# Second experts: rows gathered one block further ahead, copied by ScalarE, turned by VectorE in 32x32 squares

**Profiler page.** How to read it: one execution, slowest core, us unless ns; L and a number is a source line. 1 busy time by engine, 2 the same in 40 slices (tenths; PEclk the granted TensorE clock), 3 DMA queues, 4 the chain that set the end, 5 groups by cost and what they waited for, 6 DMA issues and landing times. The chain is left out here.

```text
span 2363.0 us, 51858 instructions
## 1 busy us (share of the span) xinstructions
PE 2250.3 (95%) x18040; PEld 2120.8 (90%) x18041; DVE 1374.1 (58%) x3360; ACT 822.8 (35%) x2027; POOL 977.7 (41%) x1060
## 2 busy tenths in 40 slices
PE   8983899999999999999999889999999999999999
PEld 7882789888898988889898779999999999999998
DVE  7987777777867787686645443433343333333333
ACT  4540324242332424233333223333333333333333
POOL 6871224333333433333323353545353535335333
PEclk9995799999999999999999989999999999999999
DMA  8984121121212112121221131212121211211111
GB/s 267 328 305 161 49 70 45 38 73 36 75 43 64 50 41 72 37 73 42 80 76 43 46 109 45 72 48 80 42 80 44 80 45 52 71 45 43 41 46 41
DMA packets 86191, 182.95 MB, mean 77 GB/s; under 512 B 14318, under 2 KB 50929, under 8 KB 86066
## 3 DMA queue, kind: packets, MB, share of 16 engines
q0 software_dynamic: 31872, 85.58, 11.7%
q1 hardware_dynamic: 40722, 82.34, 10.5%
q10 hardware_dynamic: 13472, 13.37, 1.6%
HBM read 118.94 MB, written 64.13 MB: 77 GB/s over the span
## 5 line engine op out<-in xcount | busy, mean ns | idle before, releaser
L1931 DVE SCALAR_TENSOR_TENSOR m_hl<-m_hP,m_hh 128x256 fp32r<-128x256 f32 x664 | 281.8, 424 | 519.3 <-ACT m_hh L1891 519.3
L1891 ACT ACTIVATE m_hh<-m_hP 128x256 fp32r<-128x256 f32 x664 | 255.7, 385 | 501.2 <-PE m_hP L1844 500.8
L1170 ACT ACTIVATE m_hh<-m_hP 128x512 fp32r<-128x512 f32 (+1 forms) x320 | 189.9, 594 | 599.6 <-PE m_hP L1032 598.4
L887 POOL DMA_INDIRECT y_rows<-spare,m_dest x164 | 176.9, 1078 | 522.0 <-DVE m_dest L1517 416.2
L1477 DVE SCALAR_TENSOR_TENSOR m_hl<-m_hP,m_hh 128x512 fp32r<-128x512 f32 (+1 forms) x320 | 218.2, 682 | 272.7 <-ACT m_hh L1170 269.1
L877 POOL DMA_INDIRECT spare<-h_rows,m_idx x164 | 196.4, 1198 | 56.7 <-issue 37.5
L1783 POOL DMA_INDIRECT xg<-y_rows,m_idx x168 | 165.7, 987 | 101.5 <-POOL m_idx L1779 70.6
L1794 POOL DMA_INDIRECT out_dram<-m_rows,m_dest x166 | 166.7, 1004 | 50.6 <-issue 50.6
L1779 POOL COPY m_idx<-rows_i 128x2 int32 (+1 forms) x84 | 15.5, 185 | 389.8 <-ACT m_meta L1895 361.1
L1844 PE MATMUL m_hP<-xh,w_0h 128*128 128x256 f32 x656 | 131.8, 282 | 6.5 <-issue 6.5
L1855 PE MATMUL m_yP<-w_1h,m_hh 128*128 128x256 f32 x672 | 137.3, 286 | 0.0
(11 more groups left out here) (314 smaller groups left out, 5701.7 us busy)
## 6 DMA issues: line engine op xcount, KB each, us to landing
spare<-in_moe_w_dram SPq DMA_DIRECT2D x32, 1024.0 KB, 6.9
f_in<-in_f_logit_dram SPq DMA_DIRECT2D x39, 512.0 KB, 5.8
x_in<-in_x_dram SPq DMA_DIRECT2D x39, 512.0 KB, 5.1
h_rows<-rows ACTq DMA_DIRECT2D x25, 512.0 KB, 5.8
h_rows<-spare SPq DMA_DIRECT2D x14, 512.0 KB, 6.2
xg<-y_rows,m_idx POOLq DMA_INDIRECT x168
out_dram<-m_rows,m_dest POOLq DMA_INDIRECT x166, 2.4
spare<-h_rows,m_idx POOLq DMA_INDIRECT x164
```

Of the source, the lines that this page charges most:

```text
L887: pool.indirect_dma_start(dst[:, :], bass.IndirectOffsetOnAxis(ap=dest[:, k:k + 1].bitcast(U32), axis=0), rows[(i - 1) % 2][:, k, 0:ROW].b ...
L1170: act.activation(hh[f % 2][:, tokens(i)], hP[f % 2][:, tokens(i)], ACT.Relu).then_inc(hh_ready, 1)
L1891: act.activation(hh[f % AHEAD][:], hP[f % AHEAD], ACT.Relu).then_inc(hh_ready, 1)
L1931: dve.scalar_tensor_tensor(out=hl[f % AHEAD][:], in0=hP[f % AHEAD], scalar=0.0, in1=hh[f % AHEAD][:].bitcast(F32), op0=ALU.max, op1=ALU.su ...
```

**Starting point.**

| what | value |
|---|---|
| time, median of 3 | 2360.68 us (2358.7 to 2362.45) |
| the profiled execution's own time | 2364.76 us |
| its span | 2363.0 us, 51858 instructions |
| busy share of the span | PE 95%, DVE 58%, ACT 35%, POOL 41% |
| from 1500 to 1700 us, in the second experts: busy of 200 us | PE 198.21, DVE 78.66, ACT 72.33, POOL 99.91 |
| granted clock there | 1.00 |
| TensorE's wait for gathered rows ahead of the transposes at L1834 | 3.8 us in all, 3 times |
| TensorE's transposes at L1834 | 332 |

**Reference program.**

```python
def _moe2_ref(x, w_gate, w1, w2):
    logits = x @ w_gate                       # x: 20224 x 256
    expert_idx = np.argmax(logits, axis=1)
    ...                                       # softmax
    gate_w = probs[np.arange(N), expert_idx]
    for e in range(E):
        mask = expert_idx == e
        h = np.maximum(x[mask] @ w1[e], 0.0)  # 256 -> 1024
        out[mask] = gate_w[mask, None] * (h @ w2[e])   # 1024 -> 256
```

**Change tried.** The four transposes on TensorE and their PSUM tiles are gone. The rows of block i+2 are gathered while block i is computed; ScalarE copies them from `xg` to `xr` once they have landed, at the end of block i, which frees `xg`. During the next block VectorE turns `xr` into `xT` in 16 instructions, each of which transposes the 32x32 squares at one place of all four 128x128 tiles; two or three of them stand behind each of the first seven `low` steps. `xh` and `xl` are then made from `xT`. Both halves of `yP` are now scaled by ScalarE. Before the first block, ScalarE waits for the rows of block 1 and copies them.

```diff
@@ -1772,8 +1776,9 @@
         @block.gpsimd
         def _(pool):
             def gather(i):
-                pool.wait_ge(x_turned, DH * i)
                 pool.wait_ge(meta_kept, i)
+                if not (isinstance(i, int) and i == 1):
+                    pool.wait_ge(moved_off, i - 1)
                 pool.wait_ge(gathered, 16 * T2 * i)
                 alone(pool, passed)
                 pool.tensor_copy(idx[:], c.rows_i[:, bass.ds(i * T2, T2)]).then_inc(idx_ready, 1)
@@ -1800,11 +1805,12 @@
                 if not first:
                     pool.wait_ge(scattered, 16 * T2 * (i - 1))
                 pool.sem_inc(rows_free, 1)
-                gather(i + 1)
+                gather(i + 2)
                 scatter_before(i)
 
             pool.sem_inc(split, 4)
             gather(1)
+            gather(2)
             for e in range(E):
                 first, end = blocks_of(pool, e)
 
@@ -1823,24 +1829,20 @@
                     with pool.Fori(second, after) as i:
                         pass_on(i)
             total_blocks = all_blocks(pool)
-            pool.wait_ge(gathered, 16 * T2 * (total_blocks + 2))
+            pool.wait_ge(gathered, 16 * T2 * (total_blocks + 3))
             pool.wait_ge(scattered, 16 * T2 * total_blocks)
 
         @block.tensor
         def _(pe):
-            def bring_half(i, d):
-
-                for k in range(T2):
-                    t = pe.transpose(tP[d][:, k * P:(k + 1) * P], xg[:, k, d * P:(d + 1) * P], c.ident[:])
-                t.then_inc(x_turned, 1)
-
             def up(i, b, f):
 
                 pe.wait_ge(hl_ready, FC * i + f + 1)
                 if f == 0:
-                    pe.wait_ge(xl_ready, DH * i + DH)
+                    pe.wait_ge(xh_ready, DH * i + DH)
                 terms = [(s, x, d) for s, x in ((0, xh), (1, xh), (0, xl)) for d in range(DH)]
                 for q, (s, x, d) in enumerate(terms):
+                    if f == 0 and q == 2 * DH:
+                        pe.wait_ge(xl_ready, DH * i + DH)
                     mm = pe.matmul(hP[f % AHEAD], c.w1_s[b][s][:, d, f * P:(f + 1) * P], x[:, d, :],
                                    start=(q == 0), stop=(q == len(terms) - 1))
                 mm.then_inc(h_made, 1)
@@ -1863,14 +1865,10 @@
                 for f in range(lag, FC):
                     down(i, b, f - lag)
                     up(i, b, f)
-                pe.wait_ge(gathered, 16 * T2 * (i + 2))
-                for d in range(DH):
-                    bring_half(i + 1, d)
                 for f in range(FC - lag, FC):
                     down(i, b, f)
 
             pe.sem_inc(h_used, AHEAD)
-            pe.sem_inc(x_turned, DH)
             with pe.Fori(0, E // 2) as pair:
                 for b in range(2):
                     e = 2 * pair + b
@@ -1882,8 +1880,8 @@
         @block.scalar
         def _(act):
             def high_half(i, d):
-                act.wait_ge(x_turned, DH * i + d + 1)
-                act.copy(xh[:, d, :], tP[d]).then_inc(xh_ready, 1)
+                act.wait_ge(x_turned, i)
+                act.copy(xh[:, d, :], xT[:, d, :]).then_inc(xh_ready, 1)
 
             def relu(i, f):
                 act.wait_ge(h_made, FC * i + f + 1)
@@ -1893,6 +1891,11 @@
             def keep_meta(i):
                 act.wait_ge(gathered, 16 * T2 * (i + 1))
                 act.copy(meta[:, bass.ds((i + 1) * T2, T2), :], xg[:, :, D:ROW]).then_inc(meta_kept, 1)
+
+            def move_off(i):
+                if not (isinstance(i, int) and i == 1):
+                    act.wait_ge(x_turned, i - 1)
+                act.copy(xr[:], xg[:, :, 0:D]).then_inc(moved_off, 1)
 
             def gates(i):
                 act.wait_ge(meta_kept, i + 1)
@@ -1905,9 +1908,13 @@
                 act.wait_ge(gate_ready, i + 1)
                 act.wait_ge(h_used, FC * (i + 1) + AHEAD)
                 act.activation(rows[:, 0, :], yP[0], ACT.Copy, scale=gate[:, 0:1]).then_inc(rows_a, 1)
+                act.activation(rows[:, 1, :], yP[1], ACT.Copy, scale=gate[:, 1:2]).then_inc(rows_b, 1)
 
             act.sem_inc(rows_a, 1)
+            act.sem_inc(rows_b, 1)
             keep_meta(0)
+            keep_meta(1)
+            move_off(1)
             act.sem_inc(xh_ready, DH)
             total_blocks = all_blocks(act)
             with act.Fori(0, total_blocks) as i:
@@ -1915,16 +1922,30 @@
                     relu(i, f)
                     if f == 4:
                         gates(i)
-                keep_meta(i + 1)
                 for d in range(DH):
                     high_half(i + 1, d)
+                keep_meta(i + 2)
+                move_off(i + 2)
                 hand(i)
 
         @block.vector
         def _(dve):
+            def turn(i, squares):
+                if squares.start == 0:
+                    dve.wait_ge(moved_off, i)
+                for n in squares:
+                    b, a = divmod(n, P // SQ)
+                    into, at = slice(b * SQ, (b + 1) * SQ), slice(a * SQ, (a + 1) * SQ)
+                    tokens_of = xT[into, :, :].rearrange("p d (k q) -> p k d q", k=T2)[:, :, :, at]
+                    rows_of = xr[at, :, :].rearrange("p k (d q) -> p k d q", d=DH)[:, :, :, into]
+                    t = dve.transpose(tokens_of, rows_of)
+                if squares.stop == len(SQUARES):
+                    t.then_inc(x_turned, 1)
+
             def low_half(i, d):
+                dve.wait_ge(x_turned, i)
                 dve.wait_ge(xh_ready, DH * i + d + 1)
-                dve.tensor_tensor(xl[:, d, :], tP[d], xh[:, d, :].bitcast(F32), ALU.subtract).then_inc(xl_ready, 1)
+                dve.tensor_tensor(xl[:, d, :], xT[:, d, :], xh[:, d, :].bitcast(F32), ALU.subtract).then_inc(xl_ready, 1)
 
             def low(i, f):
                 dve.wait_ge(hh_ready, FC * i + f + 1)
@@ -1939,22 +1960,17 @@
                 dve.tensor_tensor(dest[:], meta[:, here, 0:1].rearrange("p k o -> p (k o)"), c.skip[:, here],
                                   ALU.add).then_inc(dest_ready, 1)
 
-            def hand(i):
-                dve.wait_ge(gate_ready, i + 1)
-                dve.wait_ge(h_used, FC * (i + 1) + AHEAD)
-                dve.tensor_scalar(rows[:, 1, :], yP[1], gate[:, 1:2], None, ALU.mult).then_inc(rows_b, 1)
-
-            dve.sem_inc(rows_b, 1)
             dve.sem_inc(hl_ready, AHEAD)
             dve.sem_inc(xl_ready, DH)
             total_blocks = all_blocks(dve)
             with dve.Fori(0, total_blocks) as i:
                 for f in range(FC):
                     low(i, f)
+                    if f < FC - 1:
+                        turn(i + 1, SQUARES[f * len(SQUARES) // (FC - 1):(f + 1) * len(SQUARES) // (FC - 1)])
                 for d in range(DH):
                     low_half(i + 1, d)
                 destinations(i)
-                hand(i)
 
 
 def hgrn_moe_moe(nc, x, f_logit, lower_bound, moe_w_gate, moe_w1, moe_w2, moe2_w_gate, moe2_w1, moe2_w2, out):
```

More of the change, by code:

```diff
@@ L51 @@
 B2 = N // C2 + E
-COLS2 = (B2 + 2) * T2
+COLS2 = (B2 + 3) * T2
 ROW = D + 2
@@ L70 @@
 GROUP = 20
+SQ = 32
+SQUARES = range((P // SQ) ** 2)
 TILES = SLOTS // P
@@ L1729, in experts_top1 @@
         rows = sb("rows", [P, T2, D])
-        meta = sb("meta", [P, (B2 + 2) * T2, 2])
+        meta = sb("meta", [P, (B2 + 3) * T2, 2])
         gate = sb("gate", [P, T2])
@@ L1734, in experts_top1 @@
         yP = [ps(f"yP{k}", [P, CH])[:, 0:D] for k in range(T2)]
-        tP = [ps(f"tP{d}", [P, CH])[:, 0:C2] for d in range(DH)]
         passed = sem("passed")
@@ L1739, in experts_top1 @@
         idx_ready = sem("idx_ready")
+        xr = sb("xr", [P, T2, D])
+        xT = sb("xT", [P, DH, C2])
         gathered = c.xg2_gathered
@@ L1750, in experts_top1 @@
         meta_kept = sem("meta_kept")
+        moved_off = sem("moved_off")
         gate_ready = sem("gate_ready")
```

**Outcome.** Run time went down by 0.59%.

| | before | changed |
|---|---|---|
| median | 2362.31 us (2358.7 to 2369.0, 8 runs) | 2349.91 us (2344.83 to 2355.81, 8 runs) |
| ratio to before | | 0.9941, 95% interval 0.9924 to 0.9958 |
| span of the profiled execution | 2363.0 us | 2349.6 us |

What follows compares the result with a forecast made beforehand. TensorE was taken to set the time, busy 198.21 of 200 us. 2360.7 - 40 + 3 + 1.5 + 3, and 2 for the short path, gave 2330 us, 8 times in 10 between 2320 and 2349 us.

Steps and rivals of the forecast that it cites:

- The transposes cost 0.44 us in each of 83 blocks: TensorE's four transposes a block stand in the chain that ended last; over 83 blocks their removal saves 36.5 us.
- the waits for rows: Waits for gathered rows, 3.8 us in all, claimed to go with the transposes: 40 us removed together.
- The ground given: From 1500 to 1700 us, the chain that ended last runs through TensorE's matmuls and transposes alone; TensorE busy 198.21 of 200 us.
- VectorE has room: VectorE's 16 added instructions take 4 to 4.8 us a block, and with its present 4.3 us fit into 11.3 us.
- The rival that it would set the pace at 0.5 us: VectorE needs 12.3 us a block, kernel ends at 2410 us; slower by over 0.2% was given 0.13.
- The changes of expert may give back 3 us: Where the kernel changes expert, 3 us of the saving may be lost again.
- the short path's 2 us: Allowance of 2 us in the sum for ScalarE's second scaling, ahead of the first relu and low half.
- A later start of the gather: A later-freed gather tile costs nothing on GpSimd, which waited 361 us of the stage for ScalarE, 4.3 us a block.
- The second scaling costs up to 0.1 us a block: ScalarE's added 0.47 us scaling moves first relu and low half by about 0.24 us; at worst 8 us in all.
- ScalarE's wait for block 1 costs 3 us: Once, at the start, ScalarE waits for block 1 ahead of the first relu, some 3 us.
- The last scatter behind one more gather costs 1.5 us: Once, at the end, the last scatter stands behind one more gather, 1.5 us.

**Why the prediction was wrong.**

The direction and the steady block were right, the size was not: 2330 us were forecast in a range from 2320 to 2349, and 2349.9 were measured. The main cause is that removing the four transposes was worth 31.8 us and not 40 (measured in the traces by leaving them out of the kernel before), and that 19.3 us of it, not 9.5, were spent again at places where the kernel is not steady: 9.5 us between the first and the last block, mostly where a low half computed from SBUF ran beside GpSimd's weight splits, 5.3 us at the start and 4.5 us at the end.

- **The transposes cost 0.44 us in each of 83 blocks, and with the waits for rows 40 us would go.** In a steady block that held: 11.73 us became 11.30. At the seven changes of expert it didn't. TensorE's pauses there were 4.8 us in all with transposes and 7.8 without, so some 3 us of the 36 had been under cover. The 3.8 us of waits for rows didn't go: with the transposes left out ScalarE waited for the same rows, 5.3 us, and the blocks behind the first of each expert exceeded the steady one by 4.4 us in all, 4.5 before. The ground given, that the chain of waits runs through TensorE alone, was misread: from 1503 to 1536 us, behind a change of expert, it ran through GpSimd's splits and the landing of rows. Removed in the middle were 32.3 us, which is 82 times 0.43 less 3.0; the start and the end won nothing, so 31.8 us in all.
- **VectorE has room, at 0.25 to 0.3 us a transpose.** It has; a transpose took 0.302 us, 4.8 us a block, and VectorE was busy for 8.98 of 11.30 us. (The 4.3 us of its other work leave out the 0.48 us scaling that the change takes from it.) The rival that it would set the pace at 0.5 us didn't happen.
- **The changes of expert may give back 3 us.** This is the step that failed most: with the short path's 2 us, 5 us were allowed for the middle, and it cost 9.5. The sum took the duration of `xl` over from the kernel before, 0.42 us, where one of its operands was in PSUM. With both in SBUF, the pair took 2.42 us instead of 0.76 beside GpSimd's splits, and TensorE waited 13 times for it, 10.2 us in all. With only the turned tile moved to PSUM no such half was long, and the middle was 6.7 us shorter. A later start of the gather, which ScalarE's copy causes, cost nothing in the sum, as the prediction had it: with that copy put ahead of the gather in the kernel without transposes, the middle was 940.27 us against 940.75. The changed kernel with the turned tile in PSUM took 943.59 us there, 2.8 more. 0.9 of that are longer pauses of TensorE at the seven changes (8.7 us against 7.8), the rest lies in the blocks behind them. Its cause stays open: the squares, their slower writing into PSUM and the second scaling were not taken apart, and a second kernel with that tile in PSUM took 1.3 us more in its middle (944.87).
- **The second scaling costs up to 0.1 us a block on the short path.** Inside an expert it cost nothing that can be seen: 11.73 less 0.44 is 11.29, and 11.30 were measured.
- **ScalarE's wait for block 1 costs 3 us.** The right term, mis-sized: 5.4 us. The rows landed 6.05 us after their issue, since 2 MB of weights filled the DMA engines, and not only the first relu but the first matmul stood behind the wait: it came 6.4 us later after ScalarE's first copy than before. With the weights held back and the matmul's release moved ahead of the wait, the rows landed in 2.60 us and the start was 4.1 us shorter, but the middle was 4.0 us longer, as ScalarE waited for GpSimd's late splits.
- **The last scatter behind one more gather costs 1.5 us.** Also mis-sized: 4.9 us. Two more indirect DMAs made the last scatter the 336th of the stage, and the 112th, the 224th and the 336th pause; this one did for 3.54 us instead of 0.30. Without the last spare gather the end took 5.46 us instead of 10.60.

**What to carry to other kernels.**

A saving per iteration times the iterations is an upper bound: the places where the loop is not steady (first iteration, change of weights, last iteration) have to be costed by themselves, here seven changes, one start and one end took most of what was lost. A duration may be carried over only with its operands in the same memories and the same neighbours at work; if an operand moves from PSUM to SBUF, the instruction has to be costed anew. Nor does a wait go with the instruction that waits: if another engine needs the same rows, it waits in its place. Look also at what an increment stands behind in an engine's queue, and whether work that nobody uses stands ahead of the last store.

**What the runs showed of the hardware.**

- GpSimd's 112th and 224th indirect DMA of the stage paused by 2.2 to 2.4 us instead of 0.30 in all eight traces, whichever instruction it was, and the 336th by 3.3 to 3.5 us in the three traces that had one: the changed kernel, that with xT in PSUM and that with the weights held back. The five with 334 had no such pause near their end. What happens in the pause isn't shown. Three traces (before, and the two made from it without transposes) also paused at the 8th, by 1.8 us.
- A VectorE transpose of four 32x32 squares of float32 in one instruction took 303 ns (median) from SBUF to SBUF and 324 ns from SBUF to PSUM. From SBUF to SBUF it was not longer beside GpSimd's splits: 287 to 309 ns over all 1,328.
- The same subtraction on VectorE with both operands in SBUF took up to 1508 ns beside GpSimd's splits instead of 425; with one operand in PSUM it never took over 426 ns. GpSimd's own subtraction took up to 1.48 us then, and at most 1.32 before.
- Where TensorE goes from one expert's loop to the next, it paused with no wait that the profile shows: 0.5 to 0.9 us with the transposes in the block ahead, 0.9 to 1.5 us without.
